# A three-layer fused kernel: splitting the first batch's y block by block, and weight splits moved ahead of a stage's end

**Profiler page.** How to read it: one execution, slowest core, us unless ns; L and a number is a source line. 1 busy time by engine, 2 the same in 40 slices (tenths; PEclk the granted TensorE clock), 3 DMA queues, 4 the chain that set the end, 5 groups by cost and what they waited for, 6 DMA issues and landing times.

```text
span 499.6 us, 8283 instructions
## 1 busy us (share of the span) xinstructions
PE 482.9 (97%) x3138; PEld 416.8 (83%) x3138; DVE 299.1 (60%) x654; ACT 265.8 (53%) x477; POOL 214.7 (43%) x195
## 2 busy tenths in 40 slices
PE   8899999999999999989979999999999999999997
PEld 7666666787898998879969888998889988899885
DVE  3587767278635434841386677777656766676450
ACT  2687787156616426443555645666437563355432
POOL 2799979921050025883345573543233531350000
PEclk9999999999999999999989999999999999999999
DMA  9999995000100000100221221212215122120103
GB/s 199 186 199 206 228 237 188 1 1 0 45 0 1 0 2 0 54 31 1 64 105 43 85 84 54 75 44 83 85 48 203 45 85 84 48 80 1 42 1 126
DMA packets 52091, 38.28 MB, mean 77 GB/s; under 512 B 34140, under 2 KB 44380, under 8 KB 51548
## 3 DMA queue, kind: packets, MB, share of 16 engines
q1 hardware_dynamic: 52052, 37.76, 28.5%
HBM read 34.60 MB, written 3.15 MB: 76 GB/s over the span
## 4 chain that ended last, share of the span: by engine, by line
PE 72%; DVE 8%; POOL 6%; SPq 4%; DMA 3%; ACT 3%; issue 2%; DVEq 0%; POOLq 0%; ACTq 0%
PE bank L1386 9%; PE bank L1385 9%; PE bank L1384 9%; PE bank L1368 8%; PE bank L1369 8%; PE bank L1367 8%; PE bank L1336 3%; PE bank L1338 3%; PE bank L1337 3%; DMA vblocks<-in_v 3%; PE bank L1154 2%; PE bank L1156 2%; PE bank L1155 2%; DVE hx L987 2%; DVE ln L1002 2%
## 5 line engine op out<-in xcount | busy, mean ns | idle before, releaser
L620 POOL TENSOR_TENSOR wraw<-wraw 128x256 f32<-128x256 f32 x64 | 81.7, 1277 | 121.5 <-DMA wraw<-in_w_in 117.7
L1367 PE MATMUL bank<-yhi,whi 128*128 128x384 f32 x224 | 75.3, 336 | 2.6 <-ACT u L793 2.1
L1386 PE MATMUL bank<-vhi,g_lo 128*128 128x512 f32 x192 | 76.3, 398 | 0.0
L1385 PE MATMUL bank<-vlo,g_hi 128*128 128x512 f32 x192 | 76.0, 396 | 0.0
L1368 PE MATMUL bank<-ylo,whi 128*128 128x384 f32 x224 | 75.7, 338 | 0.0
L1369 PE MATMUL bank<-yhi,wlo 128*128 128x384 f32 x224 | 75.2, 336 | 0.0
L1384 PE MATMUL bank<-vhi,g_hi 128*128 128x512 f32 x192 | 75.1, 391 | 0.0
L1336 PE MATMUL bank<-lnt_hi,wout_hi 128*128 128x384 f32 x128 | 45.7, 357 | 3.1 <-DVE lnt_lo L1041 3.1
L1367 PEld LDWEIGHTS bank<-yhi,whi 128*128 128x128 f32 x224 | 42.2, 188 | 7.2 <-ACT u L793 2.8
L1368 PEld LDWEIGHTS bank<-ylo,whi 128*128 128x128 f32 x224 | 42.2, 188 | 4.1
L1338 PE MATMUL bank<-lnt_lo,wout_hi 128*128 128x384 f32 x128 | 43.1, 337 | 0.0
(11 more groups left out here) (127 smaller groups left out, 1021.3 us busy)
## 6 DMA issues: line engine op xcount, KB each, us to landing
wraw<-in_w_in SPq DMA_DIRECT2D x32, 256.0 KB, 2.8
vraw<-in_w_out SPq DMA_DIRECT2D x16, 512.0 KB, 3.4
vblocks<-in_v SPq DMA_DIRECT2D x15, 256.0 KB, 5.2
kraw<-in_k SPq DMA_DIRECT2D x16, 192.0 KB, 6.8
qraw<-in_q SPq DMA_DIRECT2D x16, 192.0 KB, 4.2
out<-osb SPq DMA_DIRECT2D x12, 256.0 KB, 2.1
vw<-in_v SPq DMA_DIRECT2D x7, 384.0 KB, 7.6
win_raw<-in_w_in SPq DMA_DIRECT2D x4, 512.0 KB, 5.4
```

The lines of the kernel that those rows point to most:

```text
L620: pool.tensor_tensor(w[:, :, dst, :], w[:, :, x, :], w[:, :, y, :], ALU.subtract).then_inc(w2in_sums, 1)
L1367: pe.matmul(dst, whi[s][:, i, wb - 1, :], yhi[b][:, yb, i, :], start=(first and i == 0), stop=False, skip_group_check=True)
L1385: pe.matmul(dst, g_hi[:, n % GSLOTS, cols], vlo[s][:, odd, :], start=False, stop=False)
L1386: last = pe.matmul(dst, g_lo[:, n % GSLOTS, cols], vhi[s][:, odd, :], start=False, stop=final)
```

**Timings so far.**

| | before |
|---|---|
| time, median of 3 | 497.7 us (496.62 to 499.44) |
| profiled execution: its own time | 501.37 us |
| its span in the trace | 499.6 us |
| TensorE busy | 482.9 us (97%) |
| VectorE busy | 299.1 us (60%) |
| ScalarE busy | 265.8 us (53%) |
| GpSimd busy | 214.7 us (43%) |
| granted TensorE clock, mean | 0.996 |

**Computes.**

```python
def _moe_ref(x, w_in, w_out, g_ln):            # x: 1536 x 512, F = 1024
    h = x @ w_in
    e = np.exp(h - np.max(h, axis=-1, keepdims=True))
    sm = e / (np.sum(e, axis=-1, keepdims=True) + 1e-09)
    solu = h * sm
    mu = np.mean(solu, axis=-1, keepdims=True)
    var = np.mean((solu - mu) ** 2, axis=-1, keepdims=True)
    ln = (solu - mu) / np.sqrt(var + 1e-06) * g_ln
    return ln @ w_out

def _moe2_ref(x, w_in, w_out):                 # F = 2048
    h = x @ w_in
    g = np.where(h > 0.0, h, np.exp(np.minimum(h, 0.0)) - 1.0)
    return g @ w_out
```

**Modification.** The y blocks of the first batch are cast and subtracted one by one: ScalarE casts S1, S2, S4, S3 and A22 behind turnings 23 to 27 (counted from 0) and VectorE subtracts all seven behind the rows' statistics and turnings 25 to 28. VectorE's wide cast of five blocks at tile 10, its wide subtraction and GpSimd's five are gone. The weight subtractions of units 0 and 1 go from GpSimd to VectorE, in halves; unit 2's and the first `w2_out` pair's come to stand before the stage's end as well, with a buffer of their own. In unit 1, ScalarE takes the copies of steps 0 to 2 between the last y copies and ahead of `g_high`, VectorE adds step 3 ahead of `g_low`, and TensorE has its six output products behind steps 5 and 6 (2 and 4) and not behind 4, 5 and 6. GpSimd's sums for the second batch go from units 2 and 3 to the end of unit 3. A one-element Exp stands behind turning 30.

```diff
--- before.py
+++ after.py
+        vlo_unit0 = at("vlo_unit0", 126 * KB_, [P, 2, DM], F32R)[0]
+
+        def whi_of(u):
+            return whi_unit2 if u == 2 else whi[u % WSLOTS]
+
         VRAW_AT, VHI_AT = (162, 45, 53), (201.75, 49, 57)
         vraw = [at(f"vraw{i}", o * KB_, [P, 2, DM], F32)[0] for i, o in enumerate(VRAW_AT)]
         vlo = [at(f"vlo{i}", o * KB_, [P, 2, DM], F32R)[0] for i, o in enumerate(VRAW_AT)]
         vhi = [at(f"vhi{i}", int(o * KB_), [P, 2, DM], F32R)[0] for i, o in enumerate(VHI_AT)]
+
+        def vraw_of(u):
+            return vraw_unit0 if u == 0 else vraw[u % WSLOTS]
+
+        def vlo_of(u):
+            return vlo_unit0 if u == 0 else vlo[u % WSLOTS]
...
@@ -252,8 +266,14 @@
         PAIRS2 = 2 * UNITS2
         PER_PASS = PAIRS2 // B
         SLOT_GROUPS = (0, 2, 2, 2, 2, 2, 2)
+        FIRST_SLOT_GROUPS = (0, 0, 0, 0, 0, 2, 4)
         Y_CHUNKS = ((0, 2), (2, 4), (4, 6), (6, 7))
         Y_FIRST = 4
+
+        Y_HIGH_AT = {FIRST_STEP - 3: (S1,), FIRST_STEP - 2: (S2,), FIRST_STEP: (S4,), FIRST_STEP + 1: (S3, A22)}
+        Y_LOW_AT = {FIRST_STEP - 1: (S1,), FIRST_STEP: (S2, S4), FIRST_STEP + 1: (S3, A12), FIRST_STEP + 2: (A22,)}
+        Y_HIGH_ORDER = (S1, S2, S4, S3, A22)
+        SUMS_NEEDED = {S1: KH, S3: 2 * KH, S2: 3 * KH, S4: 4 * KH, A22: 0}
         CHAIN = ((A11, B11, 0, True), (S1, T1, 1, True), (S2, T2, 0, False), (S4, B22, 1, False),
@@ -451,11 +471,10 @@
             load_w2in(0)
             sp.wait_ge(h_in_psum, 2 * TILES)
             load_w2in(1)
+            load_w2out(0)
             sp.wait_ge(solu_ready, 2 * TILES)
             sp.wait_ge(sq_ready, TILES)
             load_w2in(2)
-            sp.wait_ge(lnt_in_psum, TURNS)
-            load_w2out(0)
             sp.wait_ge(y_in_psum, KD * GROUPS)
             load_w2out(1)
             load_w2out(2)
@@ -628,11 +647,6 @@
                 w2in_sum(u, T2, B22, T1)
                 w2in_sum(u, T4, B21, T2)
-            def split_w2in(u):
-                pool.wait_ge(w2in_hi_ready, u + 1)
-                pool.tensor_tensor(wlo[u % WSLOTS][:, :, 1:8, :], wraw[u % WSLOTS][:, :, 1:8, :],
-                                   whi[u % WSLOTS][:, :, :, :].bitcast(F32), ALU.subtract).then_inc(w2in_split, 1)
-
             def y_sum(b, dst, x, y, op):
                 t = yraw[b]
                 for i in range(KH):
@@ -649,29 +663,21 @@
                 y_sum(b, S2, S1, A11, ALU.subtract)
                 y_sum(b, S4, A12, S2, ALU.subtract)
-            def split_y(b, i):
-                pool.tensor_tensor(ylo[b][:, i, :, :], yraw[b][:, i, :, :], yhi[b][:, i, :, :].bitcast(F32),
-                                   ALU.subtract).then_inc(y_split, 1)
-
             normalise_rows(0)
             normalise_rows(1)
             w2in_blocks(0)
             normalise_rows(2)
             y_blocks_a(0)
             y_blocks_b(0)
-            pool.wait_ge(y_hi_ready, 2)
-            for i in range(A22, A21):
-                split_y(0, i)
             normalise_rows(3)
-            split_w2in(0)
             w2in_blocks(1)
             w2in_blocks(2)
-            split_w2in(1)
             for u in range(1, UNITS2 - 2):
                 w2in_blocks(u + 2)
-                if u == 2:
+                if u == 3:
+                    pool.wait_ge(*pair_used(1))
+                    pool.wait_ge(chain_step, 3 * STEPS)
                     y_blocks_a(1)
-                if u == 3:
                     y_blocks_b(1)
@@ -766,8 +772,8 @@
                 if ends_group(c):
                     copy_y(c // KF - 1)
-            def copy_y(g):
-                for o in range(KD):
+            def copy_y(g, first=0, end=KD):
+                for o in range(first, end):
                     block_of = (A11, A12) if g % HALVES == 0 else (A21, A22)
                     act.wait_ge(y_in_psum, KD * g + o + 1)
                     act.activation(yraw[g // HALVES][:, block_of[o // KH], o % KH, :], psY[o][:, 0:GT],
@@ -777,15 +783,16 @@
                 act.wait_ge(w2in_sums, 4 * (u + 1))
                 if u == 0:
                     act.wait_ge(h_in_psum, 2 * TILES)
-                act.activation(whi[u % WSLOTS][:, :, :, :], wraw[u % WSLOTS][:, :, 1:8, :], ACT.Copy).then_inc(w2in_hi_ready, 1)
+                act.activation(whi_of(u)[:, :, :, :], wraw[u % WSLOTS][:, :, 1:8, :], ACT.Copy).then_inc(w2in_hi_ready, 1)
...
             def y_high(b, i0, i1, sums):
                 act.wait_ge(y_copied, KD * HALVES * (b + 1))
-                act.wait_ge(y_sums, sums)
+                if sums:
+                    act.wait_ge(y_sums, sums)
                 act.activation(yhi[b][:, i0:i1, :, :], yraw[b][:, i0:i1, :, :], ACT.Copy).then_inc(y_hi_ready, 1)
             def copy_chain(u, k, dst):
@@ -846,19 +853,36 @@
                     if c == FIRST_STEP + 2:
                         copy_chain(0, 2, u2[:, :])
                         w2in_high(1)
+                    if c == FIRST_STEP + 3:
+                        w2in_high(2)
+                    if c == FIRST_STEP + 4:
+                        w2out_high(0)
+                        act.activation(spare[:, :], gcol[:, 0:1], ACT.Exp)
+                    for i in Y_HIGH_AT.get(c, ()):
+                        y_high(0, i, i + 1, SUMS_NEEDED[i])
             g_exp(0)
-            copy_y(GROUPS - 1)
+            copy_y(GROUPS - 1, 0, 2)
             copy_chain(0, 6, hid_y[:, 1, :])
             g_exp(1)
+
+
+            copy_chain(1, 0, u1[:, :])
+            copy_y(GROUPS - 1, 2, 3)
+            copy_chain(1, 1, v5[:, :])
+            copy_y(GROUPS - 1, 3, 4)
+            copy_chain(1, 2, u2[:, :])
             g_high(0)
-
-
-            for u in range(1, UNITS2):
+            g_high(1)
+            w2out_high(1)
+            g_exp(2)
+            copy_chain(1, 6, hid_y[:, 1, :])
+            g_exp(3)
+            g_high(2)
+
+            for u in range(2, UNITS2):
                 copy_chain(u, 0, u1[:, :])
                 g_high(2 * u - 1)
                 copy_chain(u, 1, v5[:, :])
-                if u == 1:
-                    w2out_high(0)
                 if u == UNITS2 // B + 1:
                     copy_out(0)
                     copy_out(1)
@@ -1041,27 +1065,32 @@
                 dve.scalar_tensor_tensor(lnt_lo[:, f, :], turned(c)[:, 0:GT], gcol[:, f:f + 1],
                                          lnt_hi[:, f, :].bitcast(F32), ALU.mult, ALU.subtract).then_inc(lnt_lo_ready, 1)
                 if c == KF:
-                    y_high(0, 2, 0)
-
-            def y_high(i0, i1, sums):
-                dve.wait_ge(y_copied, KD * (1 if sums == 0 else HALVES))
-                if sums:
-                    dve.wait_ge(y_sums, sums)
-                dve.tensor_copy(yhi[0][:, i0:i1, :, :], yraw[0][:, i0:i1, :, :]).then_inc(y_hi_ready, 1)
-
-            def y_low(b, i0, i1, done):
-                dve.wait_ge(y_hi_ready, done)
+                    y_top_high()
+
+            def y_top_high():
+                dve.wait_ge(y_copied, KD)
+                dve.tensor_copy(yhi[0][:, A11:A12 + 1, :, :], yraw[0][:, A11:A12 + 1, :, :]).then_inc(y_top_hi_ready, 1)
+
+            def y_low(b, i0, i1):
                 dve.tensor_tensor(ylo[b][:, i0:i1, :, :], yraw[b][:, i0:i1, :, :], yhi[b][:, i0:i1, :, :].bitcast(F32),
                                   ALU.subtract).then_inc(y_low_ready, 1)
-            def w2in_low(u):
+            def y_low_first(i):
+                dve.wait_ge(y_sums, 4 * KH)
+                if i in Y_HIGH_ORDER:
+                    dve.wait_ge(y_hi_ready, Y_HIGH_ORDER.index(i) + 1)
+                else:
+                    dve.wait_ge(y_top_hi_ready, 1)
+                y_low(0, i, i + 1)
+
+            def w2in_low(u, i):
                 dve.wait_ge(w2in_hi_ready, u + 1)
-                dve.tensor_tensor(wlo[u % WSLOTS][:, :, 1:8, :], wraw[u % WSLOTS][:, :, 1:8, :],
-                                  whi[u % WSLOTS][:, :, :, :].bitcast(F32), ALU.subtract).then_inc(w2in_low_ready, 1)
+                dve.tensor_tensor(wlo[u % WSLOTS][:, i, 1:8, :], wraw[u % WSLOTS][:, i, 1:8, :],
+                                  whi_of(u)[:, i, :, :].bitcast(F32), ALU.subtract).then_inc(w2in_low_ready, 1)
...
@@ -1100,9 +1129,6 @@
                 if t and not ends_group(t[0]):
                     low_turned(t.pop(0))
                 row_solu(m)
-                if m == TILES - 2:
-                    y_high(2, 7, 4 * KH)
-                    y_low(0, 0, 2, 2)
                 if m == 2 * TG - 2:
                     low_turned(0)
                 if m == TG:
@@ -1117,28 +1143,54 @@
                     if t:
                         low_turned(t.pop(0))
                     layernorm_factors(m // TG)
+                if m == TILES - 1:
+                    y_low_first(A11)
                 for c in t:
                     low_turned(c)
+                    if c == FIRST_STEP - 3:
+                        w2in_low(0, 0)
+                    if c == FIRST_STEP - 2:
```

(101 more changed lines are left out.)

**Forecast.** TensorE was taken to bound the kernel. Late LayerNorm stage 2.8, plus unit 1's start 4.7 (waits 3.0, clock 1.7), minus 0.5 of new waits, gave 7.0 us gained, so 490.7 us, range 488.8 to 493.8.

**After the run.** The edit saved 0.84% of the run time.

The changed kernel takes 493.05 us (median of 7, 492.71 to 494.25) and the kernel before 496.77 us (median of 7, 496.49 to 499.44, the first three of them those of the table above). The ratio is 0.9916 with a 95% interval of 0.9895 to 0.9937: 3.7 us or 0.8% less by the medians, 3.1 to 5.2 us by the interval. The forecast gain was 7.0 us.

A forecast was written before the change was run, and what follows sets the result against it.

The forecast's parts named there:

- TensorE is the bound: Whole kernel: TensorE busy 482.9 of 499.6 us, so gains come only where it idles or runs at the lower clock.
- The waits of unit 1 go: Start of hidden units: steps' waits of 0.55, 0.42 and 1.60 us for ScalarE's copies vanish, about 3.0 us start to start.
- The lower clock behind them goes too: Right behind unit 1's waits: the clock, averaging 0.57 for 4 us, no longer drops, giving 1.7 us.
- The stretch of the last rows: Late LayerNorm stage: factors come about 4 us sooner and TensorE's whole 2.8 us of waits for late low parts returns.
- GpSimd's three last rows in time: Late LayerNorm stage: with factors about 4 us sooner, GpSimd's last three rows come in time, part of the 2.8 us.
- The moved splits just fit between turnings: Between turnings: a 3.5 us step needs VectorE and ScalarE for about 2.9 at most; perhaps 0.5 us of new waits.
- The way to a slower time: Last six turnings: added casts delay lnt_hi and lnt_lo by over 1.5 us each, clock falls, about 502 us; slower 0.03.

**Why the prediction was right in its range and direction, and too large in its gain.**

Measured are 493.05 us against 496.77 us, ratio 0.9916 (0.9895 to 0.9937). The range of 488.8 to 493.8 us held the time, near its upper end. The main cause of the gain is that TensorE no longer waits for ScalarE's copies at the start of the hidden units: unit 1, from the last y product to step 0 of unit 2, takes 12.74 us and took 16.07 us at full clock, which is 3.3 us. The late LayerNorm stage adds 1.6 us and a new wait behind it takes 0.6 back: 4.3 us. On the chip of the experiments an execution of before with a mean clock of 0.999 or more takes 497.4 us (median of 21), and 4.3 under it is 493.1. The changed kernel was not timed in that series, so that this equals its 493.05 us is in part chance; in its own series the gain is 3.7 us.

The range held the time because it reached 3.1 us over the forecast. Two terms were too large, by 1.7 and 1.2 us, and nothing in the prediction allowed for either; that its width covered both is luck.

- *TensorE is the bound and only its waits and its clock count.* Right. From unit 2 to the end both kernels need 231.0 us, the same to 0.02 us.
- *The waits of unit 1 go, 3.0 us from start to start.* Right: 3.3 us. With the early splits kept and only unit 1's own order undone, the unit took 14.21 us. So of the 3.3 us, 1.47 come from the order of the copies, once the splits are early, and 1.86 from the early splits: two weight casts of 1.05 and 1.68 us no longer stand ahead of ScalarE's third copy.
- *The lower clock behind them goes too, 1.7 us.* This term failed, and it is one of two that were mis-sized. The 4 us with a mean clock of 0.57 were in the profile and cost about that much (17.6 against 16.1 us for the unit), but they belong to some executions only. Of 34 executions of the kernel before on one chip, 21 had a mean clock of 0.999 or 1.000. The kernel before with only the y splits changed has almost the same three waits, of 0.55, 0.42 and 1.57 us, and in its profile ran through them at 2.4 GHz. So the median execution of that series had nothing there to give back; for the seven executions of before that the forecast was measured against, no clock is on record. The page before already held the sign: the profiled execution's own time, 501.37 us, lay 3.7 us over the median that the forecast was subtracted from, and the profile was read as if it were the median one. The rest of that excess, some 2 us, lay in the attention stage and was taken by no term.
- *The stretch of the last rows, turnings 19 to 24, gives back 2.8 us.* The mechanism was right and the size was not: it gave 1.6 us. The factors did come earlier, and the rows started 3.1 us sooner behind turning 19 (about 4 were forecast); the statistics no longer suffer beside GpSimd's subtractions (0.16 us for the operation that took 1.53), and the two waits shrank to 0.23 us. But the rows ended only 1.6 us sooner, and that is what the stretch gave. The step that failed is "GpSimd's three last rows in time". The change takes GpSimd's subtractions away from VectorE's statistics and puts VectorE's subtractions beside GpSimd's rows; the three rows took 5.1 us, not 3.6, and TensorE waited 1.39 us for the last of them. With those VectorE subtractions moved one to two turnings later the rows took 3.6 us, the wait was gone, and the stretch fell by another 1.5 us, 3.1 in all; that kernel took 491.86 us. In the kernel before with only the y splits changed, one VectorE subtraction beside the rows, they took 4.3 us and the wait was 0.56 us.
- *The moved splits just fit between turnings, 0.5 us of new waits.* Right: 0.6 us. Nearly all of it is one y product that starts late (0.3 us of idle by the row, 0.56 by starts), where two y subtractions of 1.83 us together keep `lnt_lo` back:

```profile
229.17 1.83 DVE L1075 TENSOR_TENSOR ylo<-yraw,yhi 128x768 fp32r<-128x768 f32 x2 [2.34 <-ACT yhi L796]
...
230.92 0.61 DVE L1065 SCALAR_TENSOR_TENSOR lnt_lo<-bank,gcol,lnt_hi 128x384 fp32r<-128x384 f32 x1
...
231.58 0.45 PE L1388 MATMUL bank<-lnt_hi,wout_hi 128*128 128x384 f32 x1 [0.32 <-DVE lnt_lo L1065]
```

- *The way to a slower time: each of the last six turnings late by over 1.5 us, and the clock down with them.* It did not happen: one y product was late, by 0.6 us, and the clock stayed at 1.00.

In one line: forecast 2.8 + 3.0 + 1.7 - 0.5 = 7.0 us, found 1.6 + 3.3 + 0 - 0.6 = 4.3 us at full clock. The 3.7 us between the medians and the 3.1 to 5.2 of the interval agree with it. Not settled is how often the changed kernel loses clock in a longer series. The kernels that keep two or three of unit 1's waits had a mean clock under 0.999 in 23 of 53 executions (13 of 34, 5 of 9 and 5 of 10), those without them in 1 of 11 (the changed kernel at 0.997 in 1 of 7, and 0 of 4). So the clock term may be worth something in a share of the executions; that the change brings this is not shown, and one of the low-clock profiles lost its clock in the attention stage.

**What to carry to other kernels.**

Compare the profiled execution's own time with the median before reading a price from it: what exceeds the median, a low-clock stretch above all, should be left out of the sum or weighted by how often it comes. When work moves from GpSimd to VectorE, look at what the other engine does at the new place; a two-input VectorE operation beside a GpSimd operation on the critical path costs that path time, and one or two turnings later it cost 0.15 us here and not 1.5. Between kernels of which each execution differs by 1 to 3 us, distances between the same TensorE instructions in two traces agree to a few hundredths and split a gain that the times can't.

**What the runs showed of the hardware.**

- GpSimd's 128x1024 normalisations took 1.21 us each with no VectorE subtraction from SBUF beside them. In the changed kernel they took 1.89, 1.20 and 2.02 us in order: the first began 0.14 us behind a y subtraction (0.96 us), the third in the midst of the first half of unit 0's weight subtraction. Such a half took 1.66 us there and 1.08 us with no GpSimd work beside it. The first row had 0.82 us of the y subtraction still ahead of it and took 0.68 us longer than alone, so the later of the two mostly waited for the earlier. This agrees with the Trainium skill, "SBUF — State Buffer", section "Who interferes with whom": a VectorE instruction with two SBUF inputs contends with a GpSimd instruction that reads SBUF. Both sides paid here.
- Waits of 0.55, 0.42 and 1.60 us within 5.5 us were followed by 3.4 us at 1.2 GHz in both profiles of the kernel before; waits of 0.55, 0.42 and 1.57 us were not in the version with the y splits alone. The Trainium skill, "TensorE: Matmul & The Clock Gate", section "HAM oscillation — how this bites in real kernels", tells that TensorE-idle gaps can bring the lower clock back; the two profiles of before agree, the lower clock following idle time, and the third shows that almost the same waits need not bring it.
